# Own pair counts and PSUM banks for three early windows, and own instruction orders for the first and last chunks

### What is the reference?

```python
# conv over time, then two MLPs; x is (2, 4096, 192), 8192 tokens in all
w = softmax(weight)                       # (8 heads, 7 taps)
x = sum_k w[head, k] * x_pad[:, s + k, :] # causal, 7 taps per channel
gate = 1 / (1 + exp(-(x @ w_gate)))       # 192 -> 1536
x1 = (gate * (x @ w_val)) @ w_out1        # 1536 -> 192
h = x1 @ w_in                             # 192 -> 2048
P = a0 + a1*h + a2*h**2 + a3*h**3
Q = 1 + |b0|*|h| + |b1|*h**2
out = (P / (Q + 1e-6)) @ w_out2           # 2048 -> 192
```

### What was edited?

The rational pairs of chunk 1 keep their number, six, but come one, two and three to a window instead of two, two and two, and these windows name the banks of their tiles themselves. A table of bank and last reader, built ahead, takes the place of the search in `bank_reader` wherever the chunk is a constant. The loop now ends one chunk earlier, and the last chunk has sequences of its own on four engines. TensorE runs 16 warm-up matmuls ahead of the first tile, and the first tile orders its five matmuls and their waits by itself. The load of the logits is issued by ScalarE, that of the coefficients later; tap 0 of two of the three blocks in chunk 0 is ScalarE's. The last pairs finish `acc2_tail` ahead of `acc2_main`, and ScalarE copies and stores the last `out_main`.

```diff
+LAST_PAIRS = 2
+WARM_UPS = 16
+OWN_WINDOWS = {      # (chunk, window): rational pairs, banks of the tiles in order
+    (1, 1): ([1], [0, 1, 2, 3, 2, 3, 2, 3]),
+    (1, 2): ([2, 3], [0, 1, 2, 3, 0, 1, 0, 1, 0, 1]),
+    (1, 3): ([4, 5, 6], [2, 3, 0, 1, 2, 3, 0, 1, 0, 1, 0, 1]),
+}
@@ chunk_loop: the last chunk leaves the loop
-            with eng.Fori(FIRST_LOOPED + 1, chunks - 1) as i:
+            with eng.Fori(FIRST_LOOPED + 1, chunks - 2) as i:
                 chunk(i)
-            chunk(chunks - 1)
+            chunk(chunks - 2)
@@ sync: logits on ScalarE's queue, coef behind gate 0
-            sp.dma_start(logits[:], conv_logits).then_inc(small_in, 16)
-            sp.dma_start(coef[:], rational_coef).then_inc(small_in, 16)
             sp.dma_start(x_raw[:], ...).then_inc(x_in, 16)
             load_piece(sp, "gate", 0)
+            sp.dma_start(coef[:], rational_coef).then_inc(coef_in, 16)
@@ tensor
+            def warm_up():
+                pe.wait_ge(w_high_done, 1)
+                pe.wait_ge(conv0_tail_step, taps)
+                for _ in range(WARM_UPS):
+                    nc.tensor.matmul(acc2_tail[:, 0:G_TILES * P], up_high[:, 0:P], up_high[:, 0:G_TILES * P],
+                                     start=True, stop=True)
+            def up_first():      # instead of up_gate(0, 0, 0), which waits for all first
+                acc, cols = gate_bank(0, 0, 0), slice(0, P)
+                pe.wait_ge(w_high_done, 2)
+                pe.wait_ge(x0_main_high, 1)
+                nc.tensor.matmul(acc, up_high[:, cols], x0["high"][:], start=True, stop=False)
+                pe.wait_ge(w_low_done, 1)
+                nc.tensor.matmul(acc, up_low[:, cols], x0["high"][:], start=False, stop=False)
+                pe.wait_ge(w_low_done, 2)
+                pe.wait_ge(x0_tail_high, 1)
+                nc.tensor.matmul(acc, up_tail[:, cols], x0["tail_high"][:], start=False, stop=False)
+                pe.wait_ge(x0_tail_low, 1)
+                nc.tensor.matmul(acc, up_tail[:, cols], x0["tail_low"][:], start=False, stop=False)
+                pe.wait_ge(x0_main_low, 1)
+                nc.tensor.matmul(acc, up_high[:, cols], x0["low"][:], start=False, stop=True).then_inc(gate_ready, 1)
@@ tensor, chunk 1 (windows 1 to 3 likewise on ScalarE, VectorE, GpSimd)
             up_h(1, 1, 0)
-            up_h(1, 1, 1)
-            down_gated(1, 0, 0)
             up_gate(1, 1, 0)
             up_gate(1, 1, 1)
+            down_gated(1, 0, 0)
             up_gate(1, 1, 2)
             up_val(1, 1, 0)
             up_val(1, 1, 1)
             up_val(1, 1, 2)
+            up_h(1, 1, 1)
...
@@ scalar: tap 0 of two blocks of chunk 0, and the end
+            nc.scalar.activation(conv[:, 0:BLOCKS - 1], x_raw[:, 0:BLOCKS - 1, 0:HALF], ACT.Identity,
+                                 scale=tap_w[:, 0:1]).then_inc(conv_step, 1)
...
+            copy_out_main(chunks + 1)
+            act.wait_ge(out_main_copied, chunks)
+            act.dma_start(out_chunks[chunks - 1, 0:P, :], out_main[:]).then_inc(out_main_sent, 16)
@@ vector
+            split_weights("gate", 0)
             split_x0_tail(0)
-            split_weights("gate", 0)
...
-            copy_last_out()
```

More of the change, by code:

```diff
@@ L173, in pair_of, with loop_bank, window_tiles @@
             return count, place % pairs2 * 2
+        def loop_bank(w, place):
+            return (w * UP_TILES + place) % UP_BANKS
+        def window_tiles(i, w):
+            if (i, w) in OWN_WINDOWS:
+                pairs, banks = OWN_WINDOWS[i, w]
+            else:
+                pairs = [pair_of(i, w, p)[0] for p in range(2)]
+                banks = [place if draining(i) else loop_bank(w, place) for place in range(UP_TILES)]
+            tiles = [("h", count, bank) for count, bank in zip(pairs, banks[0:2 * len(pairs):2]) if count is not None]
+            if is_chunk(i):
+                banks = banks[2 * len(pairs):]
+                for n, kind in enumerate(("gate", "val")):
+                    tiles += [(kind, i * tiles1 + (w * G_TILES + b + 1), banks[n * G_TILES + b]) for b in range(G_TILES)]
+            return tiles
@@ new lines, in build @@
+        bank_of, reader_of = {}, {}
+        last_reader = [(None, 0)] * UP_BANKS
+        for window in range((chunks + 2) * WINDOWS):
+            for kind, number, bank in window_tiles(window // WINDOWS, window % WINDOWS):
+                bank_of[kind, number] = bank
+                reader_of[kind, number] = last_reader[bank:bank + (2 if kind == "h" else 1)]
+                if kind == "h":
+                    last_reader[bank:bank + 2] = [(denom_done, number)] * 2
+                else:
+                    last_reader[bank] = (sigmoid_done if kind == "gate" else gated_done, number)
@@ L175, in bank_reader, with readers @@
+        def readers(i, w, kind, number, place, tiles):
+            if isinstance(i, int):
+                return reader_of[kind, number]
+            return [bank_reader(i, w, place + a) for a in range(tiles)]
         def bank_reader(i, w, place):
             place -= UP_BANKS
[L178 to L192, removed]
@@ L194, in up_bank @@
-        def up_bank(i, w, place, tiles=1):
-            first = place if draining(i) else (w * UP_TILES + place) % UP_BANKS
-            return up_ps[:, first * T:(first + tiles) * T]
+            if place < 0:
+                place += UP_TILES
+                i, w = before(i, w, 1)
+            if place < H_TILES:
+                return denom_done, pair_of(i, w, place // 2)[0]
+            if place in GATE_PLACES:
+                return sigmoid_done, i * tiles1 + (w * G_TILES + GATE_PLACES.index(place) + 1)
@@ new lines, in bank_reader, with up_bank, gate_bank, val_bank @@
+            return gated_done, i * tiles1 + (w * G_TILES + VAL_PLACES.index(place) + 1)
+        def up_bank(i, w, kind, number, place, tiles=1):
+            first = bank_of[kind, number] if isinstance(i, int) else loop_bank(w, place)
+            return up_ps[:, first * T:(first + tiles) * T]
+        def gate_bank(i, w, b):
+            return up_bank(i, w, "gate", i * tiles1 + (w * G_TILES + b + 1), GATE_PLACES[b])
+        def val_bank(i, w, b):
+            return up_bank(i, w, "val", i * tiles1 + (w * G_TILES + b + 1), VAL_PLACES[b])
@@ L198, in ring, with pair_banks @@
+        def pair_banks(i, w, p):
+            return up_bank(i, w, "h", pair_of(i, w, p)[0], 2 * p, 2)
         def ring(tensor, j, tiles=2, pairs=RING):
@@ L272, in store @@
             def store(n):
-                if isinstance(n, int) and n == chunks - 1:
-                    sp.wait_ge(last_out_copied, 1)
-                else:
+                if not isinstance(n, int) or n < chunks - 1:
                     sp.wait_ge(out_main_copied, n + 1)
-                sp.dma_start(out_chunks[n, 0:P, :], out_main[:]).then_inc(out_main_sent, 16)
+                    sp.dma_start(out_chunks[n, 0:P, :], out_main[:]).then_inc(out_main_sent, 16)
                 sp.wait_ge(out_tail_summed, n + 1)
@@ L291, in _ @@
             chunk_loop(sp, chunk)
+            chunk(chunks - 1)
             store(chunks - 2)
@@ L298, in _, with up @@
         def _(pe):
[L299 to L303, removed]
+            def up(acc, reader, col, x):
+                semaphore, count = reader
+                if semaphore is not None:
+                    after(pe, semaphore, count)
+                cols = slice(col, col + P)
                 nc.tensor.matmul(acc, up_high[:, cols], x["high"][:], start=True, stop=False)
@@ L329, in up_h @@
                         weights_split(split_count("out2", 0))
-                    for a in range(2):
-                        up(i, w, 2 * p + a, 2 * d_ff1 + (j + a) * P, x1).then_inc(h_ready, 1)
+                    banks = pair_banks(i, w, p)
+                    for a, reader in enumerate(readers(i, w, "h", count, 2 * p, 2)):
+                        up(banks[:, a * T:(a + 1) * T], reader, 2 * d_ff1 + (j + a) * P, x1).then_inc(h_ready, 1)
             def down_fraction(i, w, p):
@@ L370, in down_last @@
                     weights, low = down2[:, j + a], ring(frac_low, j + a, 1, LOW_RING)
-                    last = j + a == tiles2 - 1
-                    nc.tensor.matmul(acc2_tail[:], weights[:, 2 * P:2 * d_model], low, start=False, stop=last)
-                    nc.tensor.matmul(acc2_main[:], weights[:, 0:P], low, start=False, stop=last).then_inc(down2_done, 1)
+                    nc.tensor.matmul(acc2_tail[:], weights[:, 2 * P:2 * d_model], low, start=False,
+                                     stop=j + a == tiles2 - 1).then_inc(last_tail_done, 1)
+                for a in range(2):
+                    weights, low = down2[:, j + a], ring(frac_low, j + a, 1, LOW_RING)
+                    nc.tensor.matmul(acc2_main[:], weights[:, 0:P], low, start=False,
+                                     stop=j + a == tiles2 - 1).then_inc(down2_done, 1)
+            def warm_up():
[18 more added lines that the diff above has]
```

(313 more changed lines are left out.)

242 lines of the change are left out of this document (120 added, 122 removed).

### What does the profiler show before the change?

How to read it: one execution, slowest core, us unless ns; L and a number is a source line. 1 busy time by engine, 2 the same in 40 slices (tenths; PEclk the granted TensorE clock), 3 DMA queues, 4 the chain that set the end, 5 groups by cost and what they waited for, 6 DMA issues and landing times.

```text
span 1309.2 us, 16870 instructions
## 1 busy us (share of the span) xinstructions
PE 1259.6 (96%) x5440; PEld 1022.5 (78%) x5440; DVE 1252.4 (96%) x1201; ACT 1105.6 (84%) x1278; POOL 658.4 (50%) x337
## 2 busy tenths in 40 slices
PE   5989999999999999999999999999999999999866
PEld 4868888788888888888887888878888888888654
DVE  7779999999999999999999999999999999989998
ACT  6579888888988888898988888888898888888773
POOL 1425555455556456456455455555455545554433
PEclk9989999999999999999999999999999999999898
DMA  8000000000000000000000100000000000000000
GB/s 225 25 1 21 2 13 21 9 25 0 25 7 12 20 5 27 0 12 20 8 24 0 32 0 12 20 8 24 0 21 12 12 20 0 20 1 13 1 13 12
DMA packets 15960, 23.66 MB, mean 18 GB/s; under 512 B 2240, under 2 KB 10048, under 8 KB 15936
## 3 DMA queue, kind: packets, MB, share of 16 engines
q1 hardware_dynamic: 14160, 21.30, 5.7%
q10 hardware_dynamic: 1776, 2.06, 0.7%
HBM read 13.13 MB, written 6.29 MB: 15 GB/s over the span
## 4 chain that ended last, share of the span: by engine, by line
PE 87%; DVE 8%; issue 3%; ACT 1%; POOL 1%; DMA 0%; SPq 0%; DVEq 0%; POOLq 0%; ACTq 0%
PE up_ps L304 11%; PE up_ps L305 10%; PE up_ps L306 10%; PE up_ps L307 10%; PE up_ps L308 10%; PE acc_main L311 7%; PE acc_main L312 7%; PE acc_main L314 7%; PE acc_tail L313 7%; PE acc_tail L315 7%; DVE denom L1201 1%; DVE numer L1164 1%; DVE denom L1191 1%; DVE denom L1154 1%; DVE numer L1172 1%
## 5 line engine op out<-in xcount | busy, mean ns | idle before, releaser
L983 POOL TENSOR_TENSOR frac_low<-denom,seed 128x1024 fp32r<-128x1024 f32 x126 | 377.3, 2994 | 526.9 <-DVE denom L1201 524.9
L974 POOL TENSOR_TENSOR gated_low<-gated,gated_high 128x512 fp32r<-128x512 f32 x192 | 264.1, 1392 | 109.6 <-ACT gated_high L658 109.6
L304 PE MATMUL up_ps<-x_high,up_high 128*128 128x512 f32 x640 | 254.8, 398 | 34.6 <-DVE x_low L1233 15.9
L305 PE MATMUL up_ps<-x_high,up_low 128*128 128x512 f32 x640 | 251.7, 393 | 0.0
L306 PE MATMUL up_ps<-x_low,up_high 128*128 128x512 f32 x640 | 251.4, 393 | 0.0
L307 PE MATMUL up_ps<-x_tail_high,up_tail 128*128 128x512 f32 x640 | 251.0, 392 | 0.0
L308 PE MATMUL up_ps<-x_tail_low,up_tail 128*128 128x512 f32 x640 | 250.8, 392 | 0.0
L678 ACT ACTIVATE numer<-up_ps,coef 128x1024 f32<-128x1024 f32 x128 | 154.4, 1206 | 34.2 <-PE up_ps L308 30.7
L1164 DVE TENSOR_TENSOR numer<-up_ps,numer 128x1024 f32<-128x1024 f32 x128 | 156.2, 1220 | 24.6 <-ACT seed L669 18.6
L669 ACT ACTIVATE seed<-up_ps,coef 128x1024 f32<-128x1024 f32 x128 | 142.6, 1114 | 41.3 <-PE up_ps L308 27.9
L304 PEld LDWEIGHTS up_ps<-x_high,up_high 128*128 128x128 f32 x640 | 121.5, 190 | 69.5 <-DVE denom L1154 21.4
(11 more groups left out here) (87 smaller groups left out, 2254.7 us busy)
## 6 DMA issues: line engine op xcount, KB each, us to landing
x_raw<-x_chunks SPq DMA_DIRECT2D x16, 393.0 KB, 3.1
out_chunks<-out_main SPq DMA_DIRECT2D x16, 256.0 KB, 2.1
tail_twice<-conv SPq DMA_DIRECT2D x60, 64.0 KB, 2.0
out_chunks<-tail_part SPq DMA_DIRECT2D x16, 128.0 KB, 2.3
numer<-w_out SPq DMA_DIRECT2D x1, 1536.0 KB, 8.5
seed<-w_out ACTq DMA_DIRECT2D x1, 1152.0 KB, 14.5
denom<-w_in SPq DMA_DIRECT2D x2, 512.0 KB, 4.7
denom<-w_gate SPq DMA_DIRECT2D x1, 576.0 KB, 5.8
```

Of the source, the lines that this page charges most:

```text
L304: nc.tensor.matmul(acc, up_high[:, cols], x["high"][:], start=True, stop=False)
L305: nc.tensor.matmul(acc, up_low[:, cols], x["high"][:], start=False, stop=False)
L974: nc.gpsimd.tensor_tensor(gated_low[:, b], gated[:, b], gated_high[:, b], ALU.subtract).then_inc(gated_low_done, 1)
L983: nc.gpsimd.tensor_tensor(ring(frac_low, j, 2, LOW_RING), ring(denom, j), ring(seed, j), ALU.mult).then_inc(frac_low_done, 1)
```

### How long did it take before?

| | before |
|---|---|
| median of 3 runs | 1311.95 us |
| profiled execution, its own time | 1310.99 us |
| its span in the trace | 1309.2 us |
| TensorE busy (PE) | 1259.6 us, 96% |
| VectorE busy (DVE) | 1252.4 us, 96% |
| ScalarE busy (ACT) | 1105.6 us, 84% |
| GpSimd busy (POOL) | 658.4 us, 50% |
| mean granted TensorE clock | 0.99 |

### What was predicted before the run?

The prediction took TensorE to bound nearly the whole run, with VectorE close behind. Gains of 4 + 6 + 3 = 13 us, less 1 us for new waits, took 1312 to 1300 us, range 1292 to 1309 us.

### What happened to the run time?

About level: a run takes 0.35% less time than it did.

The changed kernel takes 1306.08 us (median of 6 runs, 1305.19 to 1308.37) against 1311.51 us (6 runs, 1310.07 to 1312.54); the ratio is 0.9965, 95% interval 0.9954 to 0.9976. It is faster by 5.4 us in the medians. The forecast was 1300 us. In the three sets of runs of this document the kernel before has medians of 1311.51, 1310.94 and 1311.37 us, so the medians of two changed kernels can be compared only to about 0.6 us, and intervals of the ratios reach about 1.5 us to either side.

The account below looks back on a forecast made before the run.

Parts of the forecast that it names:

- the start: Up to the first matmuls: earlier work and full clock give 4.5 us together, of which 4 us are counted.
- chunk 1: In chunk 1: removing TensorE's 4.9 us denominator wait and 2 us of slow matmuls gives 6 us of 6.9.
- the last chunk and the drain: At the run's end: VectorE sets the pace; closing small gaps and moving the last copy to ScalarE give 3 us.
- the 1 us set aside for new waits: Whole kernel: 1 us taken off the summed gain of 13 us for new waits.
- The loop gives nothing: From 360 to 1150 us: TensorE is busy 789.68 of 790 us and sequences stay, so no gain.
- the warm-up's clock: At the start: warm-up matmuls bring the clock up, so the first ten real matmuls save 0.20 us each, 2 us.
- The second part: At the start: three matmuls before x_low, one tap moved to ScalarE and x issued earlier give about 2.5 us.
- What was kept back for wants elsewhere: At the start: 4 of 4.5 us kept, since weights and sigmoids are wanted earlier too.
- The other side: Chunk 1: two 4.9 us waits replace one, VectorE carries that to the end, about 1316 us; slower by over 0.2%: 0.06.

### Why the prediction failed in size, and where the 5.4 us come from

**Main cause.** The kernel is faster chiefly because chunk 1 no longer puts two rational pairs, and with them all four PSUM banks, ahead of the gates, so that TensorE doesn't wait 4.9 us for a denominator. With chunk 1's pair counts, banks and orders put back together the kernel took 1309.23 us instead of 1306.08, and the wait was there again (5.1 us). A marker, ScalarE's copy of `acc1_tail` behind a chunk's last gated matmul, shows what each stage gives. At the end of chunk 1 it starts at 136.1 us with chunk 1 put back, and with the change at 132.5 us in one profile and at 133.6 us in another, in which TensorE's clock fell behind a wait of 2.1 us. So chunk 1 gives 3.6 or 2.5 us. The start gives 1.2 us (137.3 us before against 136.1), the last chunk some 1 us. In the two profiles 1.2 + 3.6 + 0.9 is the 5.7 us by which the spans differ. The twelve loop chunks behind chunk 1 take 934.1 us in both, so a lead is neither lost nor won in the loop: the stages add up.

**What failed.** The forecast was a gain of 12 us and 5.4 us came. All three terms of the sum came out too large (the start 4 us, chunk 1 6 us, the last chunk and the drain 3 us), and the 1 us set aside for new waits was too small: the new waits at the start (1.4 us) and in chunk 1 (2.1 us) are 3.5 us.

**The loop gives nothing.** Right: TensorE is busy 789.26 of 790 us there, as before.

**The start, forecast 4 us, measured 1.2.** The forecast took 2 us for the warm-up's clock and 2.5 for an earlier start of the convolution and for matmuls ahead of x_low.
- The warm-up does nearly what was said: without it the 14th matmul came 1.6 us later and chunk 0 ended 1.7 us later. The kernel took 1307.66 us.
- The second part gave 1.0 us of 2.5: without the warm-up the 14th matmul started at 20.09 us, against 21.11 us before. How it divides among the order of the first tile, the tap on ScalarE and the new orders of chunk 0 was not tried. What failed in it was the earlier start of the convolution. The forecast looked at the load of x, now issued at 0.75 instead of 1.66 us, and missed that the tap weights need the logits. These had been issued first and landed after 1.7 us; now ScalarE issues them at the same moment as x, and 3.5 KB take 3.5 us. The first tap starts at 5.82 instead of 4.89 us. With the logits first again it started at 4.54 us and chunk 0 ended 1.1 us earlier, at 58.5 us. The Trainium skill, "DMA: Bandwidth & Descriptors", section "Issuing engines are not separate DMA queues", has it that transfers started by different engines run on the same 16 DMA engines and interleave. The two landing times, 1.6 us with the logits first and 3.5 us beside the load of x, agree with it.
- What was kept back for wants elsewhere (0.5 us) was too little: TensorE waits 0.8 us for a gate and 0.6 us for a weight split on VectorE between 20 and 30 us, where it had no wait before. 1.0 + 1.6 - 1.4 is the 1.2 us.

**Chunk 1, forecast 6 of 6.9 us, measured 2.5 to 3.6.** This is the largest term and the step that reasoned wrongly. It took the stall of 4.9 us and the slow matmuls behind it (2 us) as recovered but for a remainder, by VectorE's 6.2 idle us from 80 to 100 us. VectorE did fill most of them (18.74 of 20 us busy). But TensorE's idle time from 60 to 120 us only fell from 5.7 to 3.1 us, mostly a new wait of 2.1 us for gated_low: GpSimd had to wait for ScalarE, whose rounding stood behind a square that waited for VectorE. With the rounding moved ahead of the whole next pair the wait vanished and two others came (1.7 us for a denominator, 1.5 us for a sigmoid), since ScalarE first waited 1.25 us for the rounding's buffer and the next pair came 1.5 us later; chunk 1 ended at 133.6 us, and the time was 1306.44 us. ScalarE and VectorE hand each rational pair to and fro, and in that trial their chain, not a bank alone, held TensorE up. That every order of chunk 1 would do so is not shown: a place for the rounding between the next pair and the square was not tried.

**The last chunk and the drain, forecast 3 us, measured about 1.** That VectorE sets the pace was right and should have given a smaller number: before, it was busy 68.3 of 70 us from 1230 to 1300 us, and of the 3 us only the copy of 0.69 us had a row behind it. With the old orders put back for the last chunk the kernel took 1307.45 us, and behind chunk 13 it took 237.8 us, just as before, though it kept ScalarE's copy and the new end. The copy did leave the chain (2.1 us instead of 2.6 from VectorE's last frac_low to the end of the tail sum), but the last store then took 2.5 instead of 2.2 us, so 0.2 of the 0.69 us reached the end. The rival cause, slow matmuls in the drain (the clock is 0.81 and 0.76 from 1250 to 1290 us), was tried by keeping TensorE busy through its waits: 1.1 us came back in the trace, and VectorE was then busy in all 20 us from 1250.

**The other side** (two waits for a denominator instead of one, which VectorE carries to the end, about 1316 us) did not come. No wait for a denominator was left in chunk 1, and the loop kept its length to 0.1 us in every kernel. VectorE has a slack of 15 us in the 790 us of the loop.

What stays open: the differences of 0.3 to 0.4 us in the medians (0.9 and 1.0 us by the ratios to before) between the changed kernel and those with the logits first or with a busy drain are within their spread; for these, and for the size of the warm-up's and the last chunk's share, the statement rests on the traces.

### What carries over to other kernels?

Where two engines hand work to and fro beside the one that is full, a stall's length in the trace is an upper bound on what its removal gives: ask which of them would be late next, and follow their next waits before counting the whole. Here 2.5 to 3.6 of 6.9 us came back. Before a load is called early or late, follow everything that the first consumer needs, the smallest operand too; a few KB that gate all work are best issued ahead of the large loads, not beside them. A marker instruction that occurs once a stage splits a gain of 0.4% into its parts from single profiles, where times need many runs. Compare the granted clock beside it: here one fall of the clock moved the marker by 1.1 us.

### What did the runs show of the hardware?

- The same wait of 2.1 us ahead of the same matmul ended at full clock in one profile (80 to 100 us: 1.00) and at half clock in four others (0.91): with the last chunk put back, seven matmuls from 86.97 us on started 0.43 us apart (1.2 GHz), where at 2.4 GHz it is 0.23. It costs about 1.1 us (133.6 against 132.5 us) and may be a part of the spread of the times, 1305.2 to 1308.4 us. That a wait of this length can end either way is what these five profiles show. The Trainium skill, "TensorE: Matmul & The Clock Gate", section "What's actually happening", says that the clock gate goes by how busy TensorE has been recently. The traces agree: in the four profiles the fall came behind the wait.
- Behind sixteen warm-up matmuls of 384 columns, from 9.44 to 14.19 us, and a pause of 0.5 us, the first real matmuls from 14.71 us on ran at full speed (0.23 us apart once x_low was there). Without them the first 13 started 0.43 us apart or more.
- A load of 3.5 KB took 1.6 to 1.7 us from issue to landing ahead of a load of 393 KB, and 3.2 to 3.5 us when issued at the same time by another engine.
